# First stage in an order of its own on each engine, sums of logarithms in three groups, last features from two queues

## The chip, the core and the metric

The kernel runs on one core of a Trainium2 chip. The core has five engines with instruction streams of their own, which meet only at semaphores: TensorE (PE in the profile), VectorE (DVE), ScalarE (ACT), GpSimd (POOL) and SyncE (SP), which here only issues DMAs. The metric is the device time of one execution in microseconds; lower is better. Nearly all data are float32.

## What is computed

```python
f = 1.0 / (1.0 + np.exp(-f_logit))        # q, k, v, f_logit: 4 x 8 x 768 x 48
for t in range(S):
    state = f[:, :, t, :, None] * state + np.einsum('bhd,bhe->bhde', k[:, :, t], v[:, :, t])
    y[:, :, t] = np.einsum('bhd,bhde->bhe', q[:, :, t], state)
...
h = x @ w_in                               # x: 3072 x 384, w_in: 384 x 2048
g = np.maximum(h, 0.0) + np.log1p(np.exp(-np.abs(h)))
x2 = g @ w_out                             # 2048 x 384
...
logits = x2 @ w_gate                       # 8 experts, each takes 384 tokens, best logits first
h = np.maximum(x2[mask] @ w1[e], 0.0)
out[mask] = h @ w2[e]
```

## The kernel before, in words

The attention is cut into 32 **units**: four batches, two halves of 384 time steps each (a **step** of the program, 8 in all), four pairs of heads in a step. Unit `u` belongs to step `u // 4`. Beside the attention runs the dense layer: for each step 16 **slots**, in each of which TensorE computes `hidden(n)` (three matmuls, line 1329), ScalarE and VectorE its softplus (lines 779 to 783 and 954), and TensorE `project(n - 2)` (three matmuls, line 1344). `hidden(0)` needs the features `xT` of all four units of step 0, so units 0 to 3 (`early(u)`) form a first stage without dense work, in slots of negative number. Behind the dense layer come the routing and the experts.

A unit goes through these steps:

- `F`, `turn_logits`: TensorE transposes the logits; VectorE clamps them (`prep_v`, part 0, line 552); ScalarE takes exponential and logarithm (lines 616, 618).
- `D`, `differences` (lines 1199, 1210): TensorE multiplies the logarithms by six small matrices `triangles`: the running sum in chunks of 64 and five kinds of differences of it. The five kinds lie in banks 0 to 3 of the accumulators, the running sum in bank 4. VectorE makes five of the six matrices from the sixth, `upto`, which a DMA brings. `s_D` is raised once, at the end.
- The weights: ScalarE takes seven exponentials (line 610), three in part 2 of `prep_a`, two in part 3, two in part 4, where `decay` follows (line 634). They pass through five buffers `expo`; `room` waits until the product that read a buffer is done.
- `weigh`: seven products of keys or queries with the weights (lines 670, 676), in three pieces of 3, 2 and 2; on VectorE for early units, on GpSimd for later ones.
- `T` transposes the keys (line 1221), `KV` makes chunk states (line 1234, evicted by ScalarE, lines 799 and 812), VectorE scans them (`scan_states`, line 919), `S` makes the scores (lines 1251, 1256), masked by VectorE (`scores`, lines 936, 945), `Y` adds both parts of the result (lines 1276, 1293); ScalarE evicts it (line 821) and `store_features` moves it into `xT` by DMAs (line 455): 4 for units 0 and 3, 6 for units 1 and 2.

From unit 4 on, logits aren't transposed: VectorE clamps (line 556), scans (line 566) and takes five differences (`prep_v` parts 2 to 4, line 543). The gate matrix is folded into `w_out` once: `gate_product` (line 1307), a copy (line 986), `gate_back` (line 1314), `gate_columns` (line 969); `quarter_sum` (lines 961, 964) prepares a matrix for the last step.

**What sets the order.** One formula, `first_slot(u)` and `prep_slots(u)`, gives each piece a slot, and every engine walks the slots from `FIRST` to `LAST`. All engines thus have the same order of units; an early unit comes every 4 slots, though these slots hold no dense work. `T`, `KV`, `S`, `Y` and `F` share three accumulator banks in turn (`BANKS`, `RING`), in TensorE's order. SP's list of loads and stores is written by hand and blocks at each wait. `triangles` lies in the buffer `x2s`, the logarithms in `sp`, both free before the dense layer begins.

## Time and profile before

| | us |
|---|---|
| median of three timed runs (1073.79 to 1075.77) | 1075.21 |
| the profiled execution, its own time | 1073.82 |
| its span in the trace | 1071.6 |
| TensorE busy in the span | 1001.7 (93%) |
| VectorE busy | 538.8 (50%) |
| ScalarE busy | 457.5 (43%) |
| GpSimd busy | 288.3 (27%) |
| mean granted TensorE clock | 0.966 |

Shares of the whole span mix stages that differ: a first stage without dense work, a long stage in which TensorE has dense and attention work, and the routing with the experts. So the stages are to be looked at one by one, each with the waits that end last in it. A matmul of float32 shows as two records, so counts are double those of the code.

### The profile page before, as it was taken

The numbers are of one execution on the slowest core, as the hardware profiler recorded it, in microseconds if no ns is written. First come the engines' busy times: TensorE is split into PE (matmuls) and PEld (weight loads), VectorE is DVE, ScalarE is ACT, GpSimd is POOL, SyncE is SP. The second block draws the span as 40 slices with busy tenths as digits, with TensorE's granted clock in tenths as the row PEclk, the third lists the DMA queues.
The fourth block names the chain that finished last, engine by engine and source line by source line (L and its number), as shares of the span: only waits on it lengthen the run. The fifth ranks groups of instructions, "written<-read, shape, count | busy, mean of one in ns | idle before, by whom it ended". The sixth has DMA issues, their size and how long they took to land.

```text
span 1071.6 us, 23067 instructions
## 1 busy us (share of the span) xinstructions
PE 1001.7 (93%) x9390; PEld 601.7 (56%) x9390; DVE 538.8 (50%) x1283; ACT 457.5 (43%) x1074; POOL 288.3 (27%) x279
## 2 busy tenths in 40 slices
PE   4659999999999999999999999896999999999996
PEld 4635656556556556566565554454555555555553
DVE  3665445445445455455455322474665756756600
ACT  3446466666666666566566536201011111111120
POOL 1053233343343344343243200002113113022121
PEclk8669999999999999999999999996999999999998
DMA  6740121211211211211210100012304314214120
GB/s 202 238 128 23 42 57 30 64 44 29 65 43 30 65 43 29 67 41 29 69 39 13 34 7 23 8 71 85 140 24 162 125 38 162 105 59 147 67 110 22
DMA packets 51304, 74.44 MB, mean 69 GB/s; under 512 B 27008, under 2 KB 45568, under 8 KB 48768
## 3 DMA queue, kind: packets, MB, share of 16 engines
q1 hardware_dynamic: 45824, 38.37, 12.1%
q0 software_dynamic: 5376, 34.61, 8.8%
q8 instruction: 74, 1.21, 0.5%
q14 instruction: 30, 0.25, 0.1%
HBM read 58.80 MB, written 9.44 MB: 64 GB/s over the span
## 4 chain that ended last, share of the span: by engine, by line
PE 90%; ACT 4%; DVE 2%; issue 1%; DMA 1%; POOL 1%; SPq 0%; DVEq 0%; POOLq 0%; ACTq 0%
PE banks L1329 24%; PE banks L1344 22%; PE banks L1455 13%; PE banks L1464 10%; PE banks L1376 3%; PE banks L1256 3%; PE banks L1418 3%; PE banks L1276 2%; PE banks L1251 2%; PE banks L1476 1%; PE banks L1293 1%; PE banks L1234 1%; PE banks L1210 1%; ACT work L856 1%; PE banks L1221 1%
## 5 line engine op out<-in xcount | busy, mean ns | idle before, releaser
L1329 PE MATMUL banks<-xT,wi 128*128 128x384 f32 x768 | 275.6, 497 | 7.2 <-DMA xT<-work 6.1
L1344 PE MATMUL banks<-wo,g 128*128 128x392 f32 x672 | 245.4, 501 | 0.0
L670 POOL TENSOR_TENSOR work<-work 128x384 f32<-128x384 f32 x112 | 130.0, 1180 | 266.7 <-ACT work L595 251.3
L1329 PEld LDWEIGHTS banks<-xT,wi 128*128 128x128 f32 x768 | 141.2, 191 | 101.4 <-issue 7.8
L1344 PEld LDWEIGHTS banks<-wo,g 128*128 128x128 f32 x672 | 121.2, 190 | 74.0
L1455 PE MATMUL banks<-work 128*128 128x384 f32 x384 | 147.4, 510 | 5.4 <-ACT work L856 5.4
L779 ACT ACTIVATE sp<-banks 128x384 f32<-128x384 f32 x128 | 62.9, 491 | 209.2 <-PE banks L1329 209.2
L954 DVE SCALAR_TENSOR_TENSOR g<-banks,sp 128x384 f32<-128x384 f32 x112 | 62.1, 555 | 153.2 <-ACT sp L783 153.2
L1464 PE MATMUL banks<-work 128*128 128x384 f32 x336 | 119.8, 492 | 0.0
L676 POOL TENSOR_TENSOR work<-work 128x384 f32<-128x384 f32 x84 | 84.9, 1026 | 123.7 <-ACT work L602 123.7
L861 ACT ACTIVATE work<-banks 128x384 f32<-128x384 f32 x64 | 31.4, 491 | 201.0 <-PE banks L1455 201.0
L1455 PEld LDWEIGHTS banks<-work 128*128 128x128 f32 x384 | 67.9, 191 | 42.4 <-ACT work L856 7.5
L543 DVE TENSOR_TENSOR work<-work 128x384 f32<-128x384 f32 x140 | 84.7, 638 | 0.0
L1464 PEld LDWEIGHTS banks<-work 128*128 128x128 f32 x336 | 62.2, 190 | 39.4
L783 ACT ACTIVATE sp<-sp 128x384 f32<-128x384 f32 x128 | 66.9, 523 | 4.1
L781 ACT ACTIVATE sp<-sp 128x384 f32<-128x384 f32 x128 | 66.9, 523 | 4.0
L739 POOL DMA_INDIRECT work<-in_w,widx x16 | 16.8, 1051 | 188.0 <-DVE widx L1098 185.6
L566 DVE TENSOR_TENSOR_SCAN work<-chunkstart,work 128x384 f32<-128x384 f32 x28 | 27.6, 986 | 63.6 <-ACT work L644 63.5
L919 DVE TENSOR_TENSOR_SCAN work<-work 112x336 f32<-112x336 f32 x32 | 40.8, 1274 | 34.1 <-ACT work L812 34.0
L1067 DVE TENSOR_TENSOR work<-weff,cand 128x1512 bf16<-128x1512 f32 x32 | 55.2, 1724 | 0.0
L945 DVE COPY_PREDICATED work<-levmask,banks 128x96 f32<-128x96 uint32 x192 | 50.6, 264 | 6.6
L1071 DVE TENSOR_SCALAR flag<-banks,nremT 8x63 bf16<-8x63 f32 x40 | 10.9, 272 | 82.4 <-PE banks L1418 82.4
...
## 6 DMA issues: line engine op xcount, KB each, us to landing
...
```

The source lines that it names most:

```text
L543: nc.vector.tensor_tensor(by_group(diff[:, m % 3, :], n), view, view[:, :, ref:ref + 1].broadcast_to([P, TOK // n, n]), ALU.subtract).then ...
L670: ops.tensor_tensor(dst[rows, z, :], src[rows, s, :], expo[rows, (7 * u + e) % EXPO, :], ALU.mult).then_inc(done, 1)
L676: ops.tensor_tensor(lev[rows, z, j, :].rearrange(halves, h=2, n=n), halves_of(s, n)[rows], expo[rows, (7 * u + j + 3) % EXPO, :].rearrange ...
L779: nc.scalar.activation(sp[:, m, :], h_ps[:, m, 0:TOK], ACT.Abs).then_inc(s_abs, 1)
L781: nc.scalar.activation(sp[:, m, :], sp[:, m, :], ACT.Exp, scale=-1.0).then_inc(s_ex, 1)
L783: nc.scalar.activation(sp[:, m, :], sp[:, m, :], ACT.Ln, bias=1.0).then_inc(s_ln, 1)
L954: nc.vector.scalar_tensor_tensor(out=g_last[:, ft, :] if late else g[:, n % 4, :], in0=h_ps[:, n % 2, 0:TOK], scalar=0.0, in1=sp[:, n % 2, :],
L1067: ready(V.tensor_tensor(above, weff[:, :].rearrange("p (c o) -> p c o", o=1).broadcast_to([P, NC, TMAX]), tried.rearrange("p (o t) -> p o ...
L1329: last = nc.tensor.matmul(h_ps[:, n % 2, 0:TOK], wi[:, kk, ft * P:(ft + 1) * P], xT[:, t % 2, kk, :], start=(kk == 0), stop=(kk == KT - 1))
L1344: last = nc.tensor.matmul(x2_ps[:, m, 0:OW], g[:, n % 4, m * P:(m + 1) * P], wo[:, ft, :], start=(ft == 0), stop=(ft == FT - 1))
L1455: last = nc.tensor.matmul(h_ps[:, a % 2, 0:CAP], w1_sb[:, par, n, a * P:(a + 1) * P], xgT[:, n, :], start=(n == 0), stop=(n == KT - 1))
L1464: last = nc.tensor.matmul(x2_ps[:, n, 0:DM], hid[:, a, n * P:(n + 1) * P], w2_sb[:, par, a, :], start=(a == 0), stop=(a == FT2 - 1))
```

## The change

The first stage leaves the common slots. Three lists, one for each of TensorE, ScalarE and VectorE, name the pieces of units 0 to 3, of the preparation of unit 4, of most of unit 5's and of the gate, and each engine walks its own. `T0` is the turn of keys of unit 0, `Xa`, `Xb`, `Xc` are the three groups of weights, `Wa`, `Wb`, `Wc` the three pieces of products, `log` the exponential and logarithm, `lim` the clamp, `R14` part 1 (the scan) of unit 4, `X24` its first weights, `start0` some constants, `tri0` the differences of `upto`. From slot 0 on the order is as before, but for unit 5's part 4 in slot 1, `gate_back` in slot 0, `gate_columns` in slot 1 and `quarter_sum` in slot 16.

`differences` is cut into three groups with a semaphore each: `Da` (kinds 0 and 1, banks 0 and 1), `Db` (kinds 2, 3 and most of 4, banks 2 and 3), `Dc` (the rest of kind 4 and the running sum, bank 4), so that each group of banks is filled as its readers are done. Weight 5 becomes two activations. The loads of `upto` go out from ScalarE's queue ahead of all its work. The features of a unit are stored in two halves, each behind its own eviction, and the second half of unit 3's from ScalarE's queue. SP's list is reordered. `gateT` moves to another half of its buffer.

```diff
+TENSOR_EARLY = order("""
+    F0 Da0 Db0 F1 T0 Dc0 KV0 Da1 F2 Db1 S0 Dc1 F3 Da2 Y0 T1 Db2 KV1 T2 Dc2 S1 Da3 Y1 Db3 KV2 Dc3 S2
...
-    n = first_slot(u)
-    if early(u):
-        return n - 7, n - 6, n - 5, n - 4, n - 3
-    n -= {PAIRS: 12, PAIRS + 1: 11, PAIRS + 2: 7, PAIRS + 3: 7}.get(u, 5)
+    n = first_slot(u) - (7 if u < 2 * PAIRS else 5)
...
+TAKEN = {"F": 1, "T": 1, "KV": 2, "S": 2, "Y": 2}
+BANKS = [(_u, _part, _i) for _part, _u in TENSOR_EARLY for _i in range(TAKEN.get(_part, 0))]
...
-        by_pair = banks[:, :, :].rearrange("p (a b) n -> p a (b n)", b=2)
         KINDS = 5
-        early_diff = by_pair[:, 0:2, 0:KINDS * TT * CK].rearrange("p r (k j n) -> p r k j n", k=KINDS, j=TT)
+        early_diff = banks[:, 0:4, 0:2 * TT * CK].rearrange("p (a r) (k j n) -> p a r k j n", r=2, k=2, j=TT)
+        early_last = banks[:, 2:4, 2 * TT * CK:].rearrange("p r (j n) -> p r j n", n=CK)
         early_cum = banks[:, 4, 0:TOK].rearrange("p (j r n) -> p r j n", r=2, n=CK)
+        early_end = banks[:, 4, TOK:].rearrange("p (r n) -> p r n", n=CK)
+        in_a_row = banks[:, :, :].rearrange("p b n -> p (b n)")
+        def three_kinds(r, j):
+            at = (2 + r) * 512 + j * CK
+            return in_a_row[:, at:at + 3 * TT * CK].rearrange("p (k x) -> p k x", x=TT * CK)[:, :, 0:CK]
...
-        gateT = g[:, 0:2, :].rearrange("p a n -> p (a n)")[:, 0:F1 // QUARTERS]
+        gateT = g[:, 2:4, :].rearrange("p a n -> p (a n)")[:, 0:F1 // QUARTERS]
...
+        def features_out(engine, u, r):
...
+                for r in range(1 if u == PAIRS - 1 else 2):
+                    sp_.wait_ge(s_yev, 2 * u + r + 1)
+                    features_out(nc.sync, u, r)
...
             load_f(1)
             load_v(0)
+            load_kq(1)
             for r in range(2):
...
-            for u in (1, 2):
-                load_kq(u)
-                load_v(u)
-                if u == 1:
-                    load_f(2)
+            load_f(2)
+            load_v(1)
+            load_kq(2)
+            load_v(2)
+            load_f(3)
+            load_kq(3)
+            load_f(4)
...
             load_wi(0)
-            load_f(3)
             sp_.wait_ge(s_wgpad, 1)
             sp_.dma_start(wg[:, :, 0:E], w_gate.rearrange("(k p) e -> p k e", p=P)).then_inc(s_woT, 16)
             sp_.dma_start(woT, w_outT.rearrange("(k p) f -> p k f", p=P)).then_inc(s_woT, 16)
-            load_kq(3)
+            load_kq(4)
+            load_v(3)
+            load_f(5)
             load_wo(0)
-            load_v(3)
-            load_f(4)
+            load_v(4)
             load_wi(1)
-            load_kq(4)
-            load_v(4)
-            load_wo(1)
-            sp_.dma_start(con[:, :], cst[:, ROUTE0:]).then_inc(s_con, 16)
+            load_kq(5)
             for u in range(UNITS):
-                if 5 <= u + 4 < UNITS:
+                store_features(u)
+                if u == 1:
+                    load_v(5)
+                    load_wo(1)
+                    sp_.dma_start(con[:, :], cst[:, ROUTE0:]).then_inc(s_con, 16)
+                if 6 <= u + 4 < UNITS:
...
+                    act.wait_ge(s_Da, u + 1)
+                    room(0)
+                    early_weight(0, kinds[:, 0, :, 0], 1.0).then_inc(s_exp, 1)
+                    room(1)
+                    early_weight(1, kinds[:, 0, :, 1], -1.0).then_inc(s_exp, 1)
+                    room(2)
+                    early_weight(2, kinds[:, 0, :, 1], 1.0).then_inc(s_exp, 1)
                 elif i == 3:
-                    early_weight(3, 2, -1.0)
-                    early_weight(4, 3, -1.0)
+                    act.wait_ge(s_Db, u + 1)
+                    room(3)
+                    early_weight(3, kinds[:, 1, :, 0], -1.0).then_inc(s_exp, 1)
+                    room(4)
+                    early_weight(4, kinds[:, 1, :, 1], -1.0).then_inc(s_exp, 1)
                 elif i == 4:
-                    early_weight(5, 4, -1.0)
-                    early_weight(6, KINDS, -1.0)
+                    room(5)
+                    early_weight(5, early_last[0:ROWS], -1.0, slice(0, TT - 1))
+                    act.wait_ge(s_Dc, u + 1)
+                    early_weight(5, early_end[0:ROWS].rearrange("p r (o n) -> p r o n", o=1), -1.0,
+                                 slice(TT - 1, TT)).then_inc(s_exp, 1)
+                    room(6)
+                    early_weight(6, early_cum[0:ROWS], -1.0).then_inc(s_exp, 1)
...
+            for r in range(2):
+                at_upto = ROUTE0 + 225 + CK * r
+                act.dma_start(triangles[CK * r:CK * r + CK, KINDS, :],
+                              cst[CK * r:CK * r + CK, at_upto:at_upto + CK]).then_inc(s_upto, 16)
             act.preload_act_table_set("natural_log_exp_and_others")
             act.sem_inc(s_y, 1)
-            for n in range(FIRST, LAST):
-                if 0 <= n < FT * STEPS:
+            for name, u in SCALAR_EARLY:
+                if name in PARTS:
+                    evict(name, u)
+                    if (name, u) == ("Y", PAIRS - 1):
+                        act.wait_ge(s_yev, 2 * PAIRS)
+                        features_out(act, u, 1)
+                elif name == "log":
+                    prep_a(act, u, 1 if early(u) else 0)
+                else:
+                    prep_a(act, u, {"Xa": 2, "Xb": 3, "Xc": 4, "X2": 2, "X3": 3, "X4": 4}[name])
...
-                if n == GATE + 1:
-                    dve.wait_ge(s_gate, 1)
-                    nc.vector.tensor_copy(gateT, x2_ps[:, 0, :]).then_inc(s_gateT, 1)
-                elif n == GATE + 3:
-                    gate_columns()
+                if n == FT:
                     quarter_sum()
-                if 0 <= n < FT * STEPS:
+                if n < FT * STEPS:
                     hidden(n)
                 for part_, u in PIECES[n]:
                     if part_ == "S":
...
+                if group == "Da":
+                    pe.wait_ge(s_nlogF, u + 1)
+                    if u == 0:
+                        pe.wait_ge(s_tri, 2 + 2 * len(SPLITS))
+                    else:
+                        pe.wait_ge(s_exp, 7 * (u - 1) + 3)
+                    for j in range(TT):
+                        for r, hd in tiles:
+                            last = sums(r, hd, j, 0, 2, early_diff[:, 0, r, :, j, :])
+                    last.then_inc(s_Da, 1)
+                elif group == "Db":
+                    if u:
+                        pe.wait_ge(s_exp, 7 * (u - 1) + 6)
+                    for j in range(TT - 1):
+                        for r, hd in tiles:
+                            sums(r, hd, j, 2, KINDS, three_kinds(r, j))
+                    for r, hd in tiles:
+                        last = sums(r, hd, TT - 1, 2, KINDS - 1, early_diff[:, 1, r, :, TT - 1, :])
+                    last.then_inc(s_Db, 1)
                 else:
-                    pe.wait_ge(s_exp, 7 * (u - 1) + 6)
...
+                    if u:
+                        pe.wait_ge(s_exp, 7 * u)
+                        pe.wait_ge(s_dec, u)
+                    for half in (0, 2):
+                        if half:
+
+                            pe.wait_ge(s_Dhalf, u + 1)
+                        for r, hd in tiles[half:half + 2]:
+                            sums(r, hd, TT - 1, KINDS - 1, KINDS, early_end[:, r])
+                        for j in range(TT):
+                            for r, hd in tiles[half:half + 2]:
+                                last = sums(r, hd, j, KINDS, KINDS + 1, early_cum[:, r, j])
+                        last.then_inc(s_Dc if half else s_Dhalf, 1)
...
-                if n == GATE:
-                    gate_product()
-                elif n == GATE + 2:
+                if n == 0:
                     gate_back()
```

ScalarE at the start of the program, before (610 are the weights, 634 `decay`, 799 the keys' eviction, 812 the chunk states'):

```order
L824 ACT_TABLE_LOAD
L616 ACTIVATE sp<-sp 128x336
L618 ACTIVATE sp<-sp 128x336
L610 ACTIVATE work<-banks 112x2x3x64 x7
L634 ACTIVATE work<-banks 112x48x6
L616 ACTIVATE sp<-sp 128x336
L618 ACTIVATE sp<-sp 128x336
L610 ACTIVATE work<-banks 112x2x3x64 x5
L799 ACTIVATE work<-banks 128x336
```

and of the change (631 the weights, 668 `decay`, 833 the keys' eviction, 638 and 640 the logarithm):

```order
L860 DMA x2s<-in_cst 64x64 x2
L862 ACT_TABLE_LOAD
L638 ACTIVATE sp<-sp 128x336
L640 ACTIVATE sp<-sp 128x336
L631 ACTIVATE work<-banks 112x2x3x64 x5
L833 ACTIVATE work<-banks 128x336
L638 ACTIVATE sp<-sp 128x336
L640 ACTIVATE sp<-sp 128x336
L631 ACTIVATE work<-banks 112x2x2x64
L631 ACTIVATE work<-banks 112x128
L631 ACTIVATE work<-banks 112x2x3x64
L668 ACTIVATE work<-banks 112x48x6
```

Unit 0's keys are evicted, and unit 1's logarithm is taken, ahead of unit 0's last two weights; before, the keys stood behind five weights of unit 1.

VectorE ahead of the first dense work, before (543 a difference of unit 5, 969 `gate_columns`, 961 and 964 `quarter_sum`, 556 a clamp, 954 the first sum of the dense layer):

```order
L543 TENSOR_TENSOR work<-work 128x384
L969 COPY wo<-banks 128x4x4x8
L961 TENSOR_TENSOR sumq<-ident 128x8
L964 TENSOR_TENSOR sumq<-sumq,ident 128x8 x2
L556 TENSOR_SCALAR work<-work 128x384
L954 SCALAR_TENSOR_TENSOR g<-banks,sp 128x384
```

and of the change (968 and 974 the scan of unit 3's states, 591 the late scan, 1036 the copy of the gate product, 569 a difference, 581 a clamp, 1003 the first sum of the dense layer):

```order
L968 SCALAR_TENSOR_TENSOR work<-work 112x336
L974 COPY work<-work 112x48
L591 SCALAR_TENSOR_TENSOR work<-chunkstart,work 128x384
L1036 COPY g<-banks 128x512
L569 TENSOR_TENSOR work<-work 128x384 x4
L581 TENSOR_SCALAR work<-work 128x384
L1003 SCALAR_TENSOR_TENSOR g<-banks,sp 128x384
L1018 COPY wo<-banks 128x4x4x8
```

Four differences of unit 5 now stand behind the copy that waits for the gate product, and `quarter_sum` is gone from here.

SP around the last features of the first stage, before (426 logits, 437 keys and queries, 444 values, 455 features):

```order
L444 DMA work<-in_v 128x288
L426 DMA work<-in_f 48x384 x2
L455 DMA xT<-work 48x3x64 x4
L437 DMA work<-in_k 48x384 x2
L437 DMA work<-in_q 48x384 x2
```

and of the change (457 logits, 468 keys and queries, 475 values, 434 features):

```order
L457 DMA work<-in_f 48x384 x2
L468 DMA work<-in_k 48x384 x2
L468 DMA work<-in_q 48x384 x2
L475 DMA work<-in_v 128x288
L434 DMA xT<-work 48x3x64 x2
L457 DMA work<-in_f 48x384 x2
```

Unit 3's features stand behind four kinds of load of unit 6, and two of the four have left for ScalarE's queue; unit 7's logits follow them.

## Rows read from the trace of the kernel before

**Rows 1.** Busy time by stretch: start:end, length, five engines (instructions), clock, DMA
```profile
0.00:79.67 79.67, 44.19 (x996) 36.39 (x997) 44.81 (x107) 33.15 (x87) 18.71 (x32) 0.72 0.60 189
79.67:85.75 6.08, 6.02 (x15) 3.34 (x15) 0.56 (x1) 2.15 (x5) 0.00 (x0) 0.73 0.15 44
85.75:670.00 584.25, 583.21 (x6169) 348.68 (x6169) 279.41 (x568) 362.78 (x863) 198.83 (x182) 1.00 0.14 40
```

**Rows 2.** Chain of waits: start, length, what; first stage, beginning and end
```profile
5.16 2.03 DMA x2s<-in_cst
...
8.19 0.43 DVE sp L552
...
9.69 0.80 PE banks L1199 x9
...
13.71 0.60 PE banks L1199 x10
...
75.65 0.61 SPq L455
...
77.60 1.94 DMA xT<-work
```

**Rows 3.** Groups by line up to 79.67: busy, mean ns, idle before and releaser
```profile
L610 ACT ACTIVATE work<-banks 112x384 f32<-112x384 f32 x28 | 11.8, 510 | 23.9 <-PE banks L1199 23.9
L670 POOL TENSOR_TENSOR work<-work 128x384 f32<-128x384 f32 x8 | 8.4, 1056 | 57.0 <-ACT work L595 52.2 <-ACT work L602 2.6 <-PE banks L1256 2.2
```

**Rows 4.** Timeline of VectorE, first stage: start, length, what, idle before
```profile
2.40 1.34 DVE L885 MEMSET banks<- 128x1536 f32 x1 [0.32 <-issue]
...
24.11 1.50 DVE L670 TENSOR_TENSOR work<-work 112x384 f32<-112x384 f32 x3 [5.39 <-ACT work L610]
...
28.95 0.85 DVE L919 TENSOR_TENSOR_SCAN work<-work 112x336 f32<-112x336 f32 x1
...
30.61 0.36 DVE L936 TENSOR_TENSOR work<-banks,leafmask 128x192 f32<-128x192 f32 x1 [0.57 <-PE banks L1256]
31.00 0.85 DVE L945 COPY_PREDICATED work<-levmask,banks 128x96 f32<-128x96 uint32 x3
...
60.82 1.02 DVE L543 TENSOR_TENSOR work<-work 128x384 f32<-128x384 f32 x1
61.76 1.16 DVE L556 TENSOR_SCALAR work<-work 128x384 f32<-128x384 f32 x1
...
74.38 1.87 DVE L964 TENSOR_TENSOR sumq<-sumq,ident 128x8 f32<-128x8 f32 x2
```

**Rows 5.** Timeline of TensorE, first stage
```profile
4.20 0.82 PE L1179 MATMUL banks<-ident,work 112*128 112x112 f32 x3 [4.20 <-DMA ident<-in_cst]
...
28.38 2.12 PE L1256 MATMUL banks<-work 48*64 48x32 f32 x72
...
62.53 4.42 PE L1307 MATMUL banks<-work,wg 128*32 128x512 f32 x24
...
68.76 1.20 PE L1256 MATMUL banks<-work 48*64 48x32 f32 x72
...
79.67 5.74 PE L1329 MATMUL banks<-xT,wi 128*128 128x384 f32 x12 [6.14 <-DMA xT<-work]
```

**Rows 6.** Timeline of SP's queue: time to issue
```profile
50.94 2.97 SPq L455 DMA_DIRECT2D xT<-work  x4
...
55.09 4.87 SPq L455 DMA_DIRECT2D xT<-work  x6
60.00 1.06 SPq L437 DMA_DIRECT2D work<-in_k  x2
...
103.28 3.09 SPq L455 DMA_DIRECT2D xT<-work  x4
...
119.25 3.83 SPq L455 DMA_DIRECT2D xT<-work  x6
```

**Rows 7.** TensorE alone by stretch: busy, clock, DMA share, GB/s
```profile
60.00:65.80 5.80, 5.62 (x63) 0.50 0.40 108
```

**Rows 8.** Line 455, 45 to 82 us: transfers' time to landing
```profile
DMA to landing us min/median/max: 1.8/3.2/7.1
```

213 lines of the change are left out of this document (107 added, 106 removed).

## Prediction

> **What bounds the kernel now.** Read the granted-clock table by stretches first [rows 1]. From 85.75 us on TensorE is busy without a gap (583.21 of 584.25 us) at full clock; before 79.67 us it is busy 44.19 us, VectorE 44.81 us, ScalarE 33.15 us: there nobody is the bound, the engines wait for one another. So only the time at which `hidden(2)` starts, 85.75, counts; what follows has the same instructions on TensorE. Then the chain of waits [rows 2] shows how this start is made. VectorE takes the differences of `upto` only after a constant landed at 7.19 (5.16 + 2.03), though TensorE's first transposes ran at 4.20 to 5.02. Then TensorE runs `differences` as one block of 4.62 us (9.69 to 14.31), and ScalarE's first exponential waits for all of it; ScalarE waits 23.9 us in four such places [rows 3]. At the end the last features land at 79.54 (77.60 + 1.94) [rows 2], TensorE starts `hidden(0)` at 79.67 after 6.14 us of idleness [rows 5], mean clock 0.73, and `hidden(2)` 6.08 us later [rows 1].
>
> **The change part by part.** All is counted on the time axis of the profiled run; F0, Da0 and so on are the names in the new lists, W the products (`weigh`), R the late units' steps of `prep_v`, lim the clamp.
>
> *Start.* The two loads of `upto` leave ScalarE's queue at about 0.7 instead of SP's at 4.53. With issue (two of 0.6) and 2.03 landing they are there at about 4, and VectorE, free of its memsets at 3.74 [rows 4], has its eight small subtractions (0.9 us, from the landing to the clamp at 8.19) done before F0 ends at 5.02 [rows 5]. Clamp to logarithm to TensorE took 1.50 us (8.19 to 9.69) and does so again: Da0 starts at 6.5 instead of 9.69, 3.2 us earlier [rows 2]. The added transfers cost ScalarE 1.2 us ahead of a table load, hidden: its first work comes at 5.45. If the constant lands late this gain goes to nothing, not below.
>
> *Three groups.* Kinds 0 and 1 are 2 of 6 kinds, so about a third of 4.62 us: 1.4 us, then 1.75 and 1.8 (the split last block adds one handover). TensorE's work stays 4.6 to 4.9 us a unit; ScalarE starts 3.2 us sooner in each unit. Weight 5 is written by two activations in place of one: that costs between nothing and one more activation of 0.42 (28 took 11.8 us busy [rows 3]), and since the two share one tile's columns I take 0.13, four times, beside other engines' work.
>
> *Own order on each engine.* With the groups, one unit's products run beside the next one's sums, and VectorE is what fills up. Its prices [rows 4]: three products 1.42 (1.50 less the overlap; 0.47 each, splits alike), scan and carry 1.1 (28.95 to 30.61 less 0.57 idle), one head of scores 1.15 (0.39 and three copies of 0.25), so 2.3 a unit, a late difference 0.47 as a product of its size, a late scan 0.97 (0.85 x 384/336); a clamp 0.43 [rows 2]. By hand: TensorE runs Da0, Db0, F1, T0, Dc0, KV0, Da1 from 6.5 to about 15 at half clock (1.4+1.75+0.8+0.8+1.8+0.9+1.3 = 8.8); ScalarE's three weights then take 1.25 and VectorE's last product of Wa1 ends at 16.3. From there VectorE has nearly no gap. Up to the end of Wc2: lim2 and lim3 0.86, KV0 and KV1 2.2, S0 and S1 4.6, Wb1, Wc1, Wb2, Wc2 3.8, Wa2 1.4, start0 and lim4 1.0, R14 0.97, together 14.8, so 31.1. Up to the scan KV3: Wa3 1.4, R24 and R34 1.9, KV2 and KV3 2.2, S2 and S3 4.6, Wb3 and Wc3 1.9, lim5 0.43, R44 0.47, together 12.9, so 44.0. There GpSimd first works for unit 4, and VectorE's two-input steps beside it took double (one difference 1.02 us, a clamp 1.16 against 0.43 [rows 4]): 0 to 3 us more. I take 2.3, as rows of before show all such steps doubled there: 46.3. (The Trainium skill, "SBUF — State Buffer", "SBUF: two separate sides", says that VectorE and GpSimd lock the port pair that they share for a whole instruction, and don't divide it; the trace agrees with its 1.16 against 0.43. By that rule all of the 2.3 is paid, by an even share about half.)
>
> *The end.* Y3's products end 1.8 later, 48.1 [rows 5], and `gate0`, now behind them on TensorE, 4.42 later at half clock [rows 5], 52.5. Eviction 0.45, ScalarE's two transfers 1.25 to issue, 1.94 to land [rows 2]: 51.8. Before, SP issued four there, the last landing 3.9 after the first began (75.65 to 79.54 [rows 2]); two beside two save 1.3 us at this place, and ScalarE's X25 behind them is 1.25 late, which `gate0` and R25 hide. (The Trainium skill, "DMA: Bandwidth & Descriptors", "Issuing engines are not separate DMA queues", says that a second issuing engine saves only issue time. By it this piece is worth 1.3 us and no transfer time, as above; were transfer time halved too, 2.3.)
>
> *SP's queue* is what the loads and the features share. Behind Wc2 (which frees the keys' buffer) now stand: k and q of unit 5 2.0, features of unit 0 2.6 to 3.1, of unit 1 3.8 to 4.9, v5, w_out and constants 1.5, features of unit 2 3.8 to 4.9, f6 1.0, k and q of unit 6 2.0, v6 0.5, two features of unit 3 1.3, landing 1.94 [rows 2, 6]; loads cost 0.5 an issue, features 0.64 to 0.81. Together 20.4 to 23.1; from 31.1 that ends at 51.5 to 54.2. I take the middle, 52.9, since half of these issues fall beside a weight load, as the slow ones before did.
>
> So three chains, gate, ScalarE's transfers and SP's, meet at 51.8 to 52.9. The handovers that I priced at nothing (some twenty; the one from landing, 79.54, to TensorE, 79.67, took 0.13, most in the chain are shorter) are another 1.1: `hidden(0)` at 54.0. From there I keep 6.08 us to `hidden(2)`, because TensorE waits or runs `gate0` just before, as it waited before: 60.1. **The sum:** 85.75 - 60.1 = 25.7 us less.
>
> *Behind it.* Unit 5's last weights and `gate_back` now lie in slots 0 and 1; GpSimd needs 7.4 us for a unit's seven products (1.06 each [rows 3]) and unit 5's turn of keys comes some 18 us after `hidden(0)`: hidden; without that cover 1 to 2 us. `quarter_sum` (three steps of 0.93 us [rows 4]) moves to slot 16 of VectorE, which is half busy from 85.75 on [rows 1]: 0 to 1 us, taken as 0. For later units f, k, q and v are issued behind the features, 3 to 5 us later; a unit comes every 16 us (119.25 less 103.28 [rows 6]) and loads run four units ahead: 0.
>
> The profiled execution took 1073.82 us (span 1071.6 and 2.2 around it). Less 25.7 that is 1048.1; the median of the three timed runs lies 1.4 above it, so 1049.5.
>
> **Rivals.**
> 1. *TensorE stays at half clock* throughout the first stage. For: its clock was 0.50 in 60.0 to 65.8 though it was busy 5.62 of 5.80 us [rows 7]. Against: it rose right behind that stretch (72 score products took 1.20 us at full clock, 2.12 at half [rows 5]), and the new order has far fewer gaps. Price: 44.19 us of work, its some 9 us at full clock stretched by 0.77, less `gate0`, its transposes and F0 (5.9), make 45; from 6.5 that is 51.7; the last unit's handovers through VectorE (2.3+0.5+1.1) and ScalarE 5.4 more, `gate0` 4.4: `hidden(0)` at 61.5, `hidden(2)` at 67.6, 18.2 us less: 1057.
> 2. *Everything fits:* full clock early and through `gate0` (2.2), no doubling beside GpSimd, SP's low end: `hidden(0)` at 50.5 and warm, `hidden(2)` 4.5 later (two products of 1.94 and transposes), 55.0: 30.7 us less, 1044.5.
> 3. *Transfers late:* the 1.5 MB of w_out now go out just ahead of unit 2's features; beside such loads transfers of features took up to 7.1 us to land, against a median of 3.2 [rows 8]. Then x comes 3 to 5 us late: 1053 to 1055.
> 4. *Slower:* the loads of later units behind the features. If SP's queue fell behind by a full unit, each of 24 later units would wait at its clamp; it decides against the change once a unit loses over 1.1 us (25.7/24); with 2 us each the time is 1049.5 + 48 = 1098. Against it: SP issues for 6.3 to 8.2 us in a unit of 16.
> 5. *It doesn't do what it says:* VectorE's or ScalarE's list stalls on a step placed too early (Xa waits for a product two places later), and the stage takes its old time: 1072 to 1077.
>
> **How the numbers follow.** Forecast 0.54 (1046 to 1053); rival 2 0.12; rival 1 0.17; rival 3 0.11; rival 5 0.03, of which 0.02 within 0.2%; rival 4 0.02, and 0.01 for a smaller slowdown of the same kind. About 0.2% (2 us) is what a measurement can tell from no change. The range takes in rivals 1 to 3 and leaves the far parts out: 1043 to 1058. Faster 0.95, same 0.02, slower 0.03.
>
> **What would show it.** In the changed profile: first `differences` product near 6.5; ScalarE waiting for them well under 23.9 us; VectorE with over 80% busy between 16 and 44; Wc2's last product near 31, SP's features of unit 3 at 49 to 51; `hidden(0)` at 54, `hidden(2)` at 60, and the same length behind it. Wrong would be: TensorE's clock at 0.50 up to `hidden(0)` (rival 1), a start made by SP's queue later than 57 (rival 3), or idle time of TensorE behind `hidden(2)` (rival 4).

## The result and the profile after

| | before | after |
|---|---|---|
| median, four runs each, same chip (us) | 1074.83 (1073.79 to 1075.77) | 1059.91 (1059.64 to 1062.84) |
| the profiled execution | 1073.82 | 1059.64 |
| its span | 1071.6 | 1057.5 |
| TensorE busy | 1001.7 | 999.0 |

The ratio is 0.987, with a 95% interval of 0.985 to 0.989. The change gains 15 us where the prediction said 25.7, and the time lies 1.9 us above the range's end. The sign was right and the size was wrong.

Busy time by stretch of the kernel after; the stretches answer to [rows 1]:

```profile
0.00:64.65 64.65, 41.77 (x1024) 33.06 (x1025) 37.79 (x97) 29.96 (x80) 11.76 (x25) 0.76 0.76 231
64.65:70.67 6.02, 4.84 (x19) 2.94 (x20) 4.93 (x8) 4.57 (x12) 4.27 (x4) 1.00 0.24 68
70.67:670.00 599.33, 593.44 (x6209) 353.66 (x6210) 287.73 (x589) 369.65 (x878) 203.07 (x187) 1.00 0.14 39
```

`hidden(0)` starts at 64.65 (forecast 54.0, before 79.67), `hidden(2)` at 70.67 (forecast 60.1, before 85.75), 6.02 us behind it (forecast 6.08). The last product of the dense layer's first matrix, `hidden(127)`, starts at 659.7 against 673.2, so 1.6 of the 15.1 us are given back in between. Everything behind it takes 397.8 us, 0.6 less than before. 15.1 - 1.6 + 0.6 is the gain of the profiled run, 14.2, within 0.1. So the missing 11.5 us of the profiled forecast (1059.64 - 1048.1) have to be sought in the first 71 us, but for 1.0.

The timeline of TensorE after, which answers to [rows 5]: start, length, what, and the idle time before it. L1251 is `differences`, L1324 and L1329 the scores, L1366 the second products of `Y`, L1380 the gate, L1402 `hidden`.

```profile
6.70 3.26 PE L1251 MATMUL banks<-x2s,sp 64*64 64x128 f32 x48 [1.63 <-ACT sp L640]
...
27.83 0.27 PE L1324 MATMUL banks<-work 48*64 48x64 f32 x2 [1.97 <-issue]
...
33.92 0.76 PE L1366 MATMUL banks<-work 64*48 64x64 f32 x17 [1.38 <-issue]
...
41.79 1.82 PE L1329 MATMUL banks<-work 48*64 48x32 f32 x68 [2.41 <-issue]
...
46.15 0.89 PE L1366 MATMUL banks<-work 64*48 64x64 f32 x24 [0.17 <-DVE work L994]
...
51.90 0.92 PE L1324 MATMUL banks<-work 48*64 48x64 f32 x24 [4.11 <-ACT work L855]
...
59.88 0.89 PE L1366 MATMUL banks<-work 64*48 64x64 f32 x24 [0.17 <-PE banks L1349]
60.70 3.74 PE L1380 MATMUL banks<-work,wg 128*32 128x512 f32 x24
64.65 2.17 PE L1402 MATMUL banks<-xT,wi 128*128 128x384 f32 x6 [0.21 <-DMA xT<-work]
...
70.67 1.56 PE L1402 MATMUL banks<-xT,wi 128*128 128x384 f32 x4 [1.19 <-DVE g L1003]
...
74.46 0.55 PE L1307 MATMUL banks<-work 64*64 64x48 f32 x24 [1.59 <-ACT work L833]
```

Three kinds of wait stand in these lines that the prediction has no term for. The first is marked "issue" (a wait for nothing that the profile shows) and falls three times into the middle of a block of equal products, where the trace names no operand as missing: 1.97 + 1.38 + 2.41 = 5.8 us. The second is the 4.11 us ahead of 51.90. The third is the 1.59 us ahead of 74.46.

ScalarE explains the second; here its line, its groups of weights (answering to [rows 3]: 6.5 us of waiting for differences in place of 23.9), and below SP's queue, which answers to [rows 6]:

```profile
51.20 0.55 ACT L855 ACTIVATE work<-banks 112x192 f32<-112x192 f32 x2 [11.25 <-DMA xT<-work]
```

```profile
L631 ACT ACTIVATE work<-banks 112x384 f32<-112x384 f32 (+2 forms) x32 | 12.6, 454 | 6.6 <-PE banks L1251 6.5
```

```profile
34.82 0.35 SPq L475 DMA_DIRECT2D work<-in_v  x1
35.21 0.43 SPq L513 DMA_DIRECT2D wi<-in_w_in  x1
...
39.11 7.81 SPq L434 DMA_DIRECT2D xT<-work  x10
...
61.26 1.91 SPq L434 DMA_DIRECT2D xT<-work  x2
```

L855 evicts unit 2's result into a buffer that unit 0's result had to leave first. Unit 0's features were issued only from 39.11 on, behind v4, which waits for Y1's products, and behind 1.5 MB of `w_in`, and then took long to land: the chain of waits has a transfer of features from 41.55 to 51.18 there. It runs beside the third "issue" stall, so that in this kernel the stall alone, if it went, would bring nothing. The landing times of the transfers of 39 to 48 us (KB each, median us), which answer to [rows 8]:

```profile
xT<-work SPq DMA_DIRECT2D x6, 36.0 KB, 9.4
...
xT<-work SPq DMA_DIRECT2D x2, 24.0 KB, 7.2
xT<-work SPq DMA_DIRECT2D x2, 12.0 KB, 7.0
```

For the first kind, the DMA view of a half microsecond at its first place, 25.0 to 25.5 us (queues: packets, MB, share of 16 engines):

```profile
q1 hardware_dynamic: 44, 0.18, 95.0%
q8 instruction: 1, 0.02, 11.2%
```

A transfer of instructions starts there, beside engines filled with weight loads, and TensorE stands still from 25.86 to 27.83. In 31 to 34 and in 39 to 42 us, around the other two stalls, there is one such transfer of 0.02 MB as well, each beside a DMA share of 1.0 (in the first of the two windows also one of 0.01 MB on another queue). So three stalls coincide with three such transfers. There are eight of that size up to 64 us, so this needs a test.

### The profile page after: what moved, and what is told of

The parts are those of the page before. It is cut to its first block, busy times and chain, and to the rows that moved or that the text cites. A ratio compares the mean times of both kernels' runs of the same rounds, so it can differ in the third digit from the quotient of the medians.

```text
span 1057.5 us, 23141 instructions
## 1 busy us (share of the span) xinstructions
PE 999.0 (94%) x9422; PEld 598.6 (57%) x9422; DVE 539.7 (51%) x1283; ACT 458.1 (43%) x1078; POOL 287.5 (27%) x279
## 2 busy tenths in 40 slices
DMA packets 51306, 74.46 MB, mean 70 GB/s; under 512 B 27009, under 2 KB 45569, under 8 KB 48769
## 4 chain that ended last, share of the span: by engine, by line
PE 90%; ACT 3%; DVE 2%; DMA 2%; issue 1%; SPq 1%; POOL 0%; ACTq 0%; POOLq 0%; DVEq 0%
PE banks L1402 24%; PE banks L1417 22%; PE banks L1538 13%; PE banks L1547 11%; PE banks L1449 3%; PE banks L1329 3%; PE banks L1501 3%; PE banks L1349 2%; PE banks L1324 2%; PE banks L1366 1%; PE banks L1559 1%; PE banks L1307 1%; DMA xT<-work 1%; ACT work L904 1%; PE banks L1294 1%
## 5 line engine op out<-in xcount | busy, mean ns | idle before, releaser
L1402 PE MATMUL banks<-xT,wi 128*128 128x384 f32 x768 | 274.1, 495 | 2.4 <-DVE g L1003 1.2
L1402 PEld LDWEIGHTS banks<-xT,wi 128*128 128x128 f32 x768 | 140.3, 190 | 96.2 <-DVE work L1003 5.9
L1547 PEld LDWEIGHTS banks<-work 128*128 128x128 f32 x336 | 62.2, 190 | 39.4
L591 DVE TENSOR_TENSOR_SCAN work<-chunkstart,work 128x384 f32<-128x384 f32 x28 | 28.4, 1014 | 61.4 <-ACT work L678 61.4
L994 DVE COPY_PREDICATED work<-levmask,banks 128x96 f32<-128x96 uint32 x192 | 50.5, 263 | 6.6
L620 ACT ACTIVATE work<-work 128x384 f32<-128x384 f32 x112 | 51.7, 509 | 4.3 <-DVE work L569 4.3
```

Of the source, the lines that this page charges most:

```text
L1402: last = nc.tensor.matmul(h_ps[:, n % 2, 0:TOK], wi[:, kk, ft * P:(ft + 1) * P], xT[:, t % 2, kk, :], start=(kk == 0), stop=(kk == KT - 1))
L1547: last = nc.tensor.matmul(x2_ps[:, n, 0:DM], hid[:, a, n * P:(n + 1) * P], w2_sb[:, par, a, :], start=(a == 0), stop=(a == FT2 - 1))
```

## The experiments

The theory: the order on the engines works as priced, and two effects of the weight loads (late features, TensorE waiting for its own instructions) and the keys' eviction behind `X45` (the last weights of unit 5) make up the miss. The rivals: the lists of the engines are slower in themselves, or TensorE's clock is the cause. Starts of `hidden(n)` are compared rather than medians wherever the effect is small, since the stretch behind `hidden(127)` took 397.8 to 399.7 us from one kernel to the next with the same instructions. Each trace is one execution, and in two kernels with the same order up to there (5 and 10) the first stall was 3.56 and 1.69 us long, so a difference of that size between two stalls proves little by itself.

**1. Features early.** SP stores the features of units 0 and 1 ahead of the second halves of `w_in` and `w_out`.

```diff
             load_f(5)
+            store_features(0)
             load_wo(0)
             load_v(4)
+            store_features(1)
             load_wi(1)
             load_kq(5)
```

> The changed kernel, with the features of units 0 and 1 issued on SP ahead of the second halves of the weights (unit 0's behind f5, unit 1's behind v4). Theory A: ScalarE's eviction of Y2 waited 11.2 us for unit 0's features, whose transfers stood behind 1.5 MB of w_in; the wait cost the chain 4 us, since scores 3 could have begun at 47.9 and not at 51.9. Then Y2 is evicted within 0.5 us of its products and the time falls by 3 to 5 us, to 1055 to 1057. Rival: the wait only hid the same time lost elsewhere (TensorE's half clock, VectorE), and the time falls by less than 1 us, to about 1059.

Measured: 1060.59 us, ratio 0.987 (0.985 to 0.989), no faster than the changed kernel and not the 1055 to 1057 that I expected; `hidden(0)` at 63.2, `hidden(2)` at 69.3, 1.3 us earlier, which the stretch behind `hidden(127)`, 1.9 us longer in this kernel's profile, hides. TensorE's timeline of this kernel:

```profile
42.95 2.13 PE L1332 MATMUL banks<-work 48*64 48x32 f32 x68 [3.37 <-issue]
...
57.69 0.89 PE L1369 MATMUL banks<-work 64*48 64x64 f32 x24 [0.17 <-PE banks L1352]
```

ScalarE's wait for features is gone, and Y3's products come 2.2 us earlier, not 4.0: the third "issue" stall grew from 2.41 to 3.37 and ended 1.2 us later than in the changed kernel, and it now stands on the chain. (A wait of 1.59 us for unit 3's logits at 18.4 lies ahead of the place where the edit changes SP's list, so the edit didn't make it.) The other 0.6 us I can't assign.

**2. Weights late.** All of w_in, w_outT and w_out behind unit 3's features. The gate then waits for w_outT, so the total says nothing; what counts is everything up to Y3.

```diff
-            load_wi(0)
-            sp_.wait_ge(s_wgpad, 1)
...
             for u in range(UNITS):
                 store_features(u)
...
+                if u == 3:
+                    sp_.wait_ge(s_wgpad, 1)
...
+                    load_wi(0)
```

> The changed kernel with all loads of w_in, w_out, its transpose, the gate and the routing constants (9.4 MB) put behind the last features of the first stage, so that 20 to 60 us has nearly free transfers; the total gets longer, since the dense layer then waits for its weights, and only the first stage up to the products of Y3 is to be read. Theory B: TensorE's three idle stretches amid a block of matmuls (1.97 us at 25.9, 1.38 at 32.5, 2.41 at 39.4), with nothing waited for, come from its instructions arriving late behind the weight loads. Then they are gone (under 0.3 us each), and with the wait for features gone too Y3's products end near 51 instead of 60.8. Rival: the stretches are TensorE's own (length of its program, its clock), and stay: then Y3 ends near 56 to 57.

Measured: 1064.57 us in one run. VectorE's, TensorE's and SP's timelines of this kernel (L711 and the first of L705 are Wc2's products, L986 the first mask of S3's scores, L969 the scan of KV3, L1367 Y3's products, L1381 the gate, L434 on SP the features of unit 3):

```profile
29.75 0.53 DVE L711 TENSOR_TENSOR work<-work 112x384 f32<-112x384 f32 x1
30.20 1.96 DVE L705 TENSOR_TENSOR work<-work 112x384 f32<-112x384 f32 x4
...
41.66 0.36 DVE L986 TENSOR_TENSOR work<-banks,leafmask 128x192 f32<-128x192 f32 x1 [1.95 <-PE banks L1330]
...
44.74 0.85 DVE L969 TENSOR_TENSOR_SCAN work<-work 112x336 f32<-112x336 f32 x1
```

```profile
32.90 1.24 PE L1330 MATMUL banks<-work 48*64 48x32 f32 x68 [0.24 <-issue]
...
46.74 0.89 PE L1367 MATMUL banks<-work 64*48 64x64 f32 x24 [0.17 <-PE banks L1350]
63.11 1.94 PE L1381 MATMUL banks<-work,wg 128*32 128x512 f32 x8 [15.47 <-DMA work<-in_w_outT]
```

```profile
50.47 1.25 SPq L434 DMA_DIRECT2D xT<-work  x2
```

Of the "issue" stalls inside blocks 0.24 us is left, and Y3's products end at 47.6 instead of 60.8, and 3.4 us earlier than the 51 that I expected from the two effects. The busy table of 16 to 44 us, first of the kernel after, then of this one, has VectorE at 17.62 (63%) and at 23.93 us (85%), TensorE's clock at 0.79 and 0.87, the DMA share at 0.89 and 0.32:

```profile
16.00:44.00 28.00, 20.66 (x625) 17.92 (x617) 17.62 (x46) 13.93 (x39) 0.00 (x0) 0.79 0.89 302
```

```profile
16.00:44.00 28.00, 21.74 (x743) 18.67 (x737) 23.93 (x68) 17.11 (x50) 4.79 (x5) 0.87 0.32 84
```

In this kernel the features land in 1.8 to 2.1 us in that part of the stage. The weight loads cost the new order 13.1 us up to Y3's end. Part of that is the clock: for the same instructions up to there TensorE was busy 38.10 us in the changed kernel (clock 0.76) and 32.99 us here (0.89). The order itself is as fast as forecast.

The two kernels also show what the stalls are. The busy table of the kernel after, each stretch from 0 to just ahead of the end of a stall:

```profile
0.00:27.81 27.81, 18.49 (x469) 15.13 (x469) 19.46 (x51) 18.22 (x47) 3.94 (x18) 1.00 0.55 162
0.00:33.90 33.90, 22.91 (x595) 18.73 (x595) 23.52 (x63) 19.76 (x50) 3.94 (x18) 0.92 0.64 208
0.00:41.77 41.77, 28.31 (x721) 23.82 (x721) 26.84 (x69) 22.93 (x60) 3.94 (x18) 0.88 0.72 227
```

The first bracket counts TensorE's matmul records up to there. The stalls stand behind 469, 595 and 721 of them, 126 apart each time. Every such stall in every kernel with the new lists stands at one of these three counts (27 stalls; the 28th, in experiment 7 with another list, behind 596). And TensorE goes on a nearly fixed time after a transfer of 0.02 MB of instructions. The times (us, to 0.1) at which this transfer starts, at which TensorE has no record left to run, and at which it goes on:

| kernel | behind | transfer | TensorE is there | goes on |
|---|---|---|---|---|
| after | 469 | 25.3 | 25.9 | 27.8 |
| after | 595 | 31.6 | 32.5 | 33.9 |
| after | 721 | 39.3 | 39.4 | 41.8 |
| experiment 2 | 469 | 22.6 | 25.2 | at once |
| experiment 2 | 595 | 26.3 | 29.3 | at once |
| experiment 2 | 721 | 30.4 | 32.7 | 32.9 |

In all 28 stalls TensorE goes on 2.2 to 2.9 us after the start of the transfer, with the weight loads and without them. So what is late beside the loads is the start of the transfer: in the kernel after 0.1 to 1.0 us before TensorE is there, in this one 2.2 to 3.0.

**3. The constant from SP again.** The two loads of `upto` return to SP's queue.

```diff
+            for r in range(2):
+                at_upto = ROUTE0 + 225 + CK * r
+                sp_.dma_start(triangles[CK * r:CK * r + CK, KINDS, :],
...
-                act.dma_start(triangles[CK * r:CK * r + CK, KINDS, :],
```

> The changed kernel with the two loads of upto back on SP's queue, behind the first keys and queries. Undoes the start. If the start is worth what the chain of waits says, Da0 begins near 9.7 instead of 6.70 and the time grows by 2.5 to 3.2 us, to 1062.5 to 1063. Rival: later waits (features, late instructions) take up the shift; then it grows by under 1 us.

Measured: 1060.51 us, ratio 0.987 (0.986 to 0.989). The first block of `differences` on TensorE's timeline:

```profile
9.66 3.26 PE L1251 MATMUL banks<-x2s,sp 64*64 64x128 f32 x48 [4.55 <-ACT sp L644]
```

The stage starts 3.0 us later, but `hidden(2)` comes at 71.12, only 0.45 later, and the median moves by 0.6: the rival, and not the 2.5 to 3.2 us that I expected. ScalarE's eviction of unit 2 comes at 51.60 instead of 51.20, after 7.79 us of waiting for the features in place of 11.25: the early start is eaten by a wait for transfers. The 3.0 us of the start are real and in this kernel worth 0.5.

**4. Keys first.** ScalarE evicts unit 4's keys ahead of unit 5's last weights in slot 1.

```diff
+                if n == 1:
+                    for part_, u in PIECES[n]:
+                        evict(part_, u)
...
-                for part_, u in PIECES[n]:
+                for part_, u in PIECES[n] if n != 1 else []:
```

> The changed kernel; in slot 1 ScalarE evicts unit 4's turned keys ahead of unit 5's last weights and decay. Theory: TensorE idled 1.59 us at 72.9 for that eviction, which stood behind 1.6 us of unit 5's work. Then this wait goes and the time falls by 1.2 to 1.7 us, to 1058 to 1058.5. Rival: the next wait is as late (the sums of hidden), and nothing changes.

Measured: 1060.47 us, ratio 0.986 (0.984 to 0.988). `hidden(2)` at 70.85, `hidden(3)` at 75.62 instead of 77.02, `hidden(127)` 1.4 earlier: the third wait is gone and its 1.4 us stay gained through the dense layer. The median doesn't show it, because the part behind `hidden(127)` took 1.6 us longer in this kernel's profile (399.4).

**5. Weights spread.** On top of 1 and 4, v5 comes ahead of unit 2's features, w_out's first half behind them, w_in's second half, w_out's second half and the constants behind unit 3's features.

```diff
-            load_wo(0)
+            store_features(0)
             load_v(4)
-            load_wi(1)
+            store_features(1)
             load_kq(5)
+            load_v(5)
+            store_features(2)
+            load_wo(0)
...
+                if u == 3:
+                    load_wi(1)
```

> The changed kernel with unit 4's keys evicted first in slot 1, the features of units 0 and 1 issued as soon as they are evicted, w_out's first half behind unit 2's features, and w_in's second half, w_out's second half and the constants behind unit 3's. Between 20 and 35 us the 4.5 MB of w_in's first half and w_out's transpose stay. Theory (instructions and features arrive late only beside weight loads): TensorE's stall at 39.4 (2.41 us) and the wait for features go, those near 26 and 33 stay, hidden(2) starts near 63 instead of 70.67 and hidden(3) another 1.4 earlier: 1050 to 1053. Rival (the stalls come at fixed places of TensorE's program): hidden(2) near 65.5 and 1053 to 1056.

Measured: 1054.28 us, ratio 0.981 (0.979 to 0.984). TensorE's timeline:

```profile
29.32 0.27 PE L1331 MATMUL banks<-work 48*64 48x64 f32 x2 [3.56 <-issue]
...
35.35 0.76 PE L1373 MATMUL banks<-work 64*48 64x64 f32 x17 [1.56 <-issue]
...
61.81 2.17 PE L1409 MATMUL banks<-xT,wi 128*128 128x384 f32 x6 [2.56 <-DMA xT<-work]
```

The third stall, which stood beside w_in's second half, is gone with that load, as the theory had it: the transfer of instructions starts at 36.8, 2.5 us earlier than in the kernel after. The two beside w_in's first half and w_outT remain, and `hidden(0)` now waits 2.56 us for unit 3's features, issued at 55.9 behind w_out's first half and unit 6's loads. `hidden(2)` comes at 66.5, not near the 63 that I expected.

**6. w_outT in thirds.** The former kernel with w_outT as three loads of 1 MB, the small loads between them.

```diff
-            sp_.dma_start(woT, w_outT.rearrange("(k p) f -> p k f", p=P)).then_inc(s_woT, 16)
+            sp_.dma_start(woT[:, 0, :], w_outT.rearrange("(k p) f -> p k f", p=P)[:, 0, :]).then_inc(s_woT, 16)
             load_kq(4)
             load_v(3)
             load_f(5)
...
+            sp_.dma_start(woT[:, 1, :], w_outT.rearrange("(k p) f -> p k f", p=P)[:, 1, :]).then_inc(s_woT, 16)
```

> As the run before it, and w_out's transpose in three pieces of 1 MB, the second and third ahead of and behind unit 1's features. Theory: less of the transfers stands in front of any one set of TensorE's instructions; the two stalls near 26 and 33 shrink to under 0.7 us each, another 2 us less: 1048 to 1051. Rival: the same bytes hold the transfers as long, only elsewhere, and the time stays within 1 us of the run before it.

Measured: 1056.25 us, ratio 0.982 (0.980 to 0.984). Stalls of 1.95 and 1.94 us remain (3.56 and 1.56; kernel 10 below, with the same loads up to there as kernel 5, has 1.69 for the first, so one such number varies by some 2 us from run to run), Y3's products end 1.5 earlier at 53.9, and `hidden(2)` is later, 67.2: the gate took 4.98 us and the first `hidden` 3.35 us, at a lower clock. The stalls didn't shrink to under 0.7 us, as I had expected: smaller pieces do little while as many bytes are in flight.

**7. One block.** The three groups of `differences` in a row, and ScalarE waits for all of them, as before.

```diff
-    F0 Da0 Db0 F1 T0 Dc0 KV0 Da1 F2 Db1 S0 Dc1 F3 Da2 Y0 T1 Db2 KV1 T2 Dc2 S1 Da3 Y1 Db3 KV2 Dc3 S2
+    F0 Da0 Db0 Dc0 F1 T0 KV0 F2 Da1 Db1 Dc1 S0 F3 Da2 Db2 Dc2 Y0 T1 KV1 T2 S1 Da3 Db3 Dc3 Y1 KV2 S2
...
+                    act.wait_ge(s_Dc, u + 1)
```

> The changed kernel with the three groups of differences in a row for each unit on TensorE, and ScalarE's first weights waiting for all of them, as before the change; the order lists else as they are. Undoes the groups. By the prediction ScalarE starts 3.2 us sooner in each unit through the groups; some of it is hidden by VectorE's work. Theory: hidden(2) comes 3 to 8 us later, 1063 to 1067. Rival: the order of the engines does it all and the groups are worth less than 1 us.

Measured: 1064.97 us, ratio 0.992 (0.990 to 0.994).

```profile
6.89 5.28 PE L1252 MATMUL banks<-x2s,sp 64*64 64x128 f32 x80 [1.63 <-ACT sp L640]
...
74.75 1.56 PE L1403 MATMUL banks<-xT,wi 128*128 128x384 f32 x4 [0.83 <-DVE g L1004]
```

`hidden(2)` comes 4.1 us later. The groups are worth 4 to 5 us; the lists, the early constant and SP's order carry the other 10, and no run tells how these divide among the three, but for the constant (experiment 3).

**8. The kernel before, weights late.** The edit of 2 on the kernel before (behind unit 2's features). It asks whether the loads cost the old order as much.

```diff
-            load_wi(0)
...
+                if u == 2:
+                    sp_.wait_ge(s_wgpad, 1)
...
+                    load_wi(0)
```

> The kernel before with all weight loads put behind unit 2's features; the total gets longer, since the gate product then waits for w_out's transpose; only the first stage up to unit 2's products (61.86 us in the kernel before) is to be read. Theory: the kernel before lost almost nothing to these loads, since TensorE idled anyway when its instructions came, so unit 2's products end at 60 to 62. Rival: the loads slow the order of before as much as that of the change, and they end at 56 or earlier.

Measured: 1099.41 us, through the late weights. The last products of unit 2, in this kernel and in the kernel before:

```profile
62.88 0.89 PE L1294 MATMUL banks<-work 64*48 64x64 f32 x24 [0.17 <-DVE work L946]
```

```profile
60.97 0.89 PE L1293 MATMUL banks<-work 64*48 64x64 f32 x24 [0.18 <-DVE work L945]
```

Without the loads this place is not earlier but 1.9 us later, and neither kernel has an "issue" stall inside a block there. Later fits TensorE's clock: up to the end of these products it was busy 37.27 us here at 0.69, and 34.79 us in the kernel before at 0.73, with the same instructions, 2.5 us more. At one clock the loads may have cost the old order at most some 0.6 us (2.5 - 1.9) at this place. That TensorE's idle time there gave its instructions time to come is how I read it; no row says so. The trace of before has no stall from which this cost could have been read.

**9. One queue.** All of unit 3's features from SP.

```diff
-                for r in range(1 if u == PAIRS - 1 else 2):
+                for r in range(2):
...
-                    if (name, u) == ("Y", PAIRS - 1):
-                        act.wait_ge(s_yev, 2 * PAIRS)
-                        features_out(act, u, 1)
```

> One part of the change undone: unit 3's second half of features goes out from SP's queue too, as the other eleven do, and nothing from ScalarE's. My theory (the three terms found so far, weight loads delaying TensorE and the features, make up the miss, and the two queues are worth their issue time only): SP then issues four transfers instead of two there, 1.3 us more, the last landing comes that much later. In the changed kernel hidden(0) started 0.21 us behind the gate product, released by a transfer, so both were there at about the same time: hidden(0) at 65.5 to 66.0 instead of 64.65, hidden(2) at 71.5 to 72.0 instead of 70.67, and the median 1060 to 1062. Rival A (the gate product covers it all): hidden(0) stays at 64.6 to 64.8. Rival B (two queues also halve the transfer time): hidden(0) at 67 or later.

Measured: 1062.54 us, ratio 0.987 (0.984 to 0.989), an interval that holds the changed kernel's. SP's queue and TensorE:

```profile
62.03 3.50 SPq L434 DMA_DIRECT2D xT<-work  x4
```

```profile
60.65 0.89 PE L1363 MATMUL banks<-work 64*48 64x64 f32 x24 [0.17 <-PE banks L1346]
61.47 4.93 PE L1377 MATMUL banks<-work,wg 128*32 128x512 f32 x24
67.00 1.21 PE L1399 MATMUL banks<-xT,wi 128*128 128x384 f32 x3 [0.59 <-DMA xT<-work]
```

67.00 is the number of rival B, but not for its reason: 0.8 us of it came before Y3. From Y3's last products to `hidden(0)` it took 6.35 us instead of 4.77, which is 1.58 more, and SP issued for 3.50 us instead of 1.91, which is 1.59 more. From the last issue to `hidden(0)` it took 1.47 us here and 1.48 with two queues. So the second queue saves issue time and nothing else (this is what the Trainium skill, "DMA: Bandwidth & Descriptors", "Issuing engines are not separate DMA queues", says; the trace agrees). At most 0.4 of it (0.59 less 0.21) showed as a wait beyond the gate, which took 4.93 us here at a lower clock and so covered the rest; beside a gate of 3.74 us, as in the changed kernel, nothing would have been covered.

**10. Last features first.** Kernel 5, with w_out's first half and unit 6's loads behind unit 3's features.

```diff
             store_features(2)
-            load_wo(0)
...
+            for u in range(3, UNITS):
+                store_features(u)
+                if u == 3:
+                    load_wo(0)
+                    load_f(6)
+                    load_kq(6)
```

> On top of the kernel with the weight loads spread: w_out's first half and unit 6's loads, which stood between the features of units 2 and 3 on SP's queue, go behind unit 3's features. There hidden(0) started at 61.81, 2.56 us behind the gate product, released by features that had been issued at 55.89 to 57.5 behind 5.1 us of other issues and a 1.5 MB load. Theory (those features landed late because of the loads ahead of them): they land within 2.2 us of issue, hidden(0) follows the gate product at 59.3 to 59.6, hidden(2) at 64.0 to 64.5, median 1052. Rival (TensorE's clock or another step of unit 5 takes the place): hidden(0) earlier but hidden(2) still at 66 or later, as TensorE would run cold or wait for the keys' eviction; median 1054.

Measured: 1056.68 us, ratio 0.983 (0.980 to 0.986). TensorE's timeline:

```profile
66.94 3.77 PE L1411 MATMUL banks<-xT,wi 128*128 128x384 f32 x6 [3.54 <-DVE g L1012]
```

`hidden(0)` comes at 58.56, 0.30 us behind the gate: the wait for features is gone (3.3 us earlier in all, 0.8 of it from ahead of Y3's end). But `hidden(2)` is 0.5 later, at 66 or later as the rival had it, and the median of 1052 that I expected didn't come. The wait moved on to what the rival had named as a possibility, another step of a later unit. The next run's timeline shows which.

**11. Gate weights later.** Kernel 10, with w_gate and w_outT behind unit 0's features.

```diff
-            sp_.wait_ge(s_wgpad, 1)
...
             store_features(0)
+            sp_.wait_ge(s_wgpad, 1)
```

> The former kernel, and w_outT (3 MB, for the gate product) and w_gate behind unit 0's features as well, so that the loads start at about 32 instead of 20.8. If TensorE's stalls inside a block of matmuls (3.56 us at 29.3 and 1.56 at 35.4 there) come from the load that fills the DMA engines just then, both go or shrink under 0.5 us, and the stage's chain is 3 to 5 us shorter up to unit 2; new ones of 1 to 3 us can come beside w_outT's transfer between 33 and 48, where instruction transfers fall; Y3's products end at 50 to 54 instead of 55.4 and hidden(2) comes at 61 to 64. Rival (the stalls follow TensorE's own place in its program and not the load): they stay where they are, at 29.3 and 35.4.

Measured: 1055.52 us, ratio 0.981 (0.979 to 0.983); `hidden(0)` at 57.34, `hidden(2)` at 65.05. TensorE's stalls, and VectorE ahead of the dense layer:

```profile
27.72 0.27 PE L1333 MATMUL banks<-work 48*64 48x64 f32 x2 [1.99 <-issue]
...
38.77 1.24 PE L1338 MATMUL banks<-work 48*64 48x32 f32 x68 [1.83 <-issue]
```

```profile
63.54 0.98 DVE L587 TENSOR_SCALAR work<-work 128x384 f32<-128x384 f32 x1 [2.96 <-DMA work<-in_f]
64.45 0.55 DVE L1012 SCALAR_TENSOR_TENSOR g<-banks,sp 128x384 f32<-128x384 f32 x1
```

The two stalls named in what I expected were kernel 5's; kernel 10 itself has 1.69 us at 27.8, 1.57 at 33.7 and 0.38 at 39.9. Of these the first stayed, beside w_in's first half, which wasn't moved; the second went with w_outT's load; the third, beside w_outT in its new place, grew to 1.83. Experiment 12, with the same order up to there, repeats it: 1.69, none, 1.11. So the rival is half right. The place in the program says where a stall can stand, behind 469, 595 or 721 records; the loads say whether it stands there and how long. At the second place the transfer of instructions starts at 28.9 here (28.4 in experiment 12), where the data take 54% (35%) of the DMA engines' time; in the kernel after it starts at 31.6, beside 99%. The sum of the stalls hardly changed (3.82 against 3.64), so moving a load from one filled stretch to another doesn't shorten them. VectorE's clamp of unit 6 waited 2.96 us for its logits, which I had put behind 1.5 MB, and the sum of the dense layer stood behind the clamp.

**12. Logits between.** Kernel 11, with unit 6's logits, keys and queries back between the features of units 2 and 3.

```diff
             store_features(2)
+            load_f(6)
+            load_kq(6)
             for u in range(3, UNITS):
```

> The kernel with w_out's first half and w_outT later, and of unit 6 the logits and the keys and queries again between the features of units 2 and 3, in the 4.6 us in which SP waits there for unit 3's result; unit 6's values and w_out stay behind. In the former kernel hidden(0) started at 57.34 right behind the gate product, but VectorE's clamp waited 2.96 us for unit 6's logits, and hidden(2) waited 2.87 us for the sum of the dense layer behind that clamp. Theory (only those logits were late): the clamp comes at about 60.6, hidden(2) at 62 to 62.5 instead of 65.05, TensorE half clocked or not; median 1051 to 1053. Rival (the keys' transfers now delay unit 3's last features): hidden(0) waits 1 to 2.5 us for them, hidden(2) at 63.5 to 65, median 1054.

Measured: 1052.95 us (1051.7 to 1053.01), ratio 0.980 (0.978 to 0.981), the best kernel here: 7 us below the changed one. `hidden(0)` follows the gate at once, so the rival falls; `hidden(2)` comes 0.6 later than the 62 to 62.5 expected.

```profile
56.79 2.20 PE L1411 MATMUL banks<-xT,wi 128*128 128x384 f32 x6
...
63.09 2.20 PE L1411 MATMUL banks<-xT,wi 128*128 128x384 f32 x6 [1.44 <-DVE g L1012]
```

No instruction was taken out, no engine's list changed but one eviction of ScalarE's; all but the 1.4 us of that eviction (experiment 4) come from where SP's loads stand. `hidden(2)` is still 3 us behind the forecast's 60.1.

## Why the prediction was wrong, step by step

- **Start, 3.2 us.** Right: `Da0` at 6.70 (6.5 forecast), 3.0 us earlier, and with the constant back on SP at 9.66.
- **Three groups.** `Da0` and `Db0` together took 3.26 us (3.15 forecast); ScalarE waited 6.5 instead of 23.9 us. Right.
- **VectorE's two sums.** With the weights out of the way (experiment 2) Wc2 ended at 30.7 (31.1 forecast), the scan of KV3 at 45.6 (46.3), Y3's products at 47.6 (48.1). The sum holds to 0.5 us, but two of its terms cancelled. Of the 14.9 us between Wc2 and that scan 1.95 were a wait for S3's scores, which the sum didn't have, and the work took the 12.9 of the forecast without the 2.3 for steps beside GpSimd. Some steps did get slower (one difference 0.85 against 0.51, a copy of 48 columns 0.99 against 0.21), but one of them stood ahead of the scan. The scores of S3, which take one operand from the accumulator banks, ran beside GpSimd in 0.36 and 0.85 us, as without it (0.36 and 0.85 at 34.24). The trace of before had that too (0.36 and 0.86 at 58.51), so "rows of before show all such steps doubled there" was a misreading; also the clamp's 0.43 is that of another line, its own being 0.35. So the reading that all of the 2.3 is paid did not come true.
- **The step that failed** is the assumption beneath these sums: that TensorE and ScalarE do their parts in the time that VectorE leaves them, with the weight loads beside. In the changed kernel Wc2 ended at 33.7 and Y3's products at 60.8, 2.6 and 12.7 later than forecast: 5.8 us of "issue" stalls, 4.0 us at ScalarE's eviction of unit 2 (S3 could have started at about 47.9, when its last input on VectorE and unit 2's products were done, and started at 51.90), and 2.9 left over. For the rest I have no single wait. TensorE's clock fits it: up to Y3's end TensorE was busy 5.1 us longer than in experiment 2 for the same instructions. How much of that lay on the chain isn't shown, nor why the clock was lower. Between Y3 and `hidden(0)` 2.0 us came back: the gate took 3.74 (4.42 forecast), and 1.1 us of handovers were not needed.
- **SP's queue** was priced by its issues and by the last landing alone. That chain was right without the weights: unit 3's features were issued at 50.5 in experiment 2 (49 to 51 forecast). In the changed kernel the queue did decide, but by the first features: they stood behind v4 and w_in, landed 9.4 us after issue (the only landing in the sum is 1.94, for unit 3's), and a buffer on ScalarE waited for them, a wait that the prediction put at nothing. Rival 3 had this mechanism, "transfers late", at another place (w_out ahead of unit 2's features) and at 3 to 5 us. With a chance of 0.11 it was rated too low, and its place wasn't looked for.
- **Two queues, 1.3 us.** Right in kind and nearly in size: 1.58, of which a gate at the lower clock hides most (experiment 9).
- **Behind it.** "hidden; without that cover 1 to 2 us" for unit 5's weights in slots 0 and 1: the cover was missing, not on GpSimd, where I looked, but on ScalarE, where the keys' eviction of unit 4 stood behind them: 1.6 us, of which experiment 4 won back 1.4. `quarter_sum` and the later loads cost nothing that the 600 us of the dense layer show.
- **The sum of the miss:** 12.7 up to Y3, less 2.0, plus 1.6, less 0.6 behind the dense layer and 0.1 between `hidden(0)` and `hidden(2)`: 11.6, against 11.5 in the profiled run. The median lay 0.3 above the profiled run where 1.4 was added, so the miss in the median is 10.4.
- **Rival 1** (half clock throughout) gave 67.6 for `hidden(2)` and 1057, nearer to the time than my forecast, for a reason that did not hold: the granted clock was 0.76 up to `hidden(0)`, not 0.50. That its number came nearer is an accident, and it was still 3 us off.
